# ScalarE writes the high parts of the expert weights, and slot 0's first expert product starts inside the last gate logits

**Profiler page.** One profiled execution on the slowest core, in us unless ns is written; L12 is line 12 of the kernel. 1 busy time (PEld: TensorE's weight loads), 2 busy tenths in 40 slices (PEclk: granted clock), 3 DMA queues, 4 the chain that ended last, 5 costly groups with the idle time before them and its releaser, 6 DMA issues.

```text
span 1042.0 us, 20851 instructions
## 1 busy us (share of the span) xinstructions
PE 993.6 (95%) x6546; PEld 864.9 (83%) x6547; DVE 520.8 (50%) x1142; ACT 347.9 (33%) x651; POOL 457.3 (44%) x379
## 2 busy tenths in 40 slices
PE   4999999999999999999999999999899999999992
PEld 3888888888889899899898998997778888877781
DVE  5788888888846435435344353363413222231211
ACT  3777777777721111211211111112122222221210
POOL 4877887776302002113012021044547667575620
PEclk9999999999999999999999999998999999999997
DMA  7676556672453320200200200066697887878400
GB/s 250 225 242 230 180 179 236 234 261 63 111 181 90 111 61 1 75 17 21 71 0 30 60 0 30 1 242 233 203 361 240 279 268 247 297 247 264 144 32 20
DMA packets 62989, 157.28 MB, mean 151 GB/s; under 512 B 11102, under 2 KB 23518, under 8 KB 58720
## 3 DMA queue, kind: packets, MB, share of 16 engines
q1 hardware_dynamic: 43216, 80.35, 24.6%
q0 software_dynamic: 16992, 71.33, 18.9%
q10 hardware_dynamic: 2736, 5.00, 1.7%
HBM read 139.78 MB, written 18.19 MB: 152 GB/s over the span
## 4 chain that ended last, share of the span: by engine, by line
PE 72%; DMA 9%; issue 6%; POOL 2%; POOLq 2%; DVE 2%; ACT 1%; SPq 1%; DVEq 0%; ACTq 0%
PE psum L796 20%; PE psum L804 18%; PE psum L708 8%; PE psum L740 8%; DMA w_sb<-w_experts 7%; PE psum L722 7%; PE psum L947 4%; PE psum L927 4%; PE psum L865 1%; POOLq L656 1%; POOL w_sb L612 1%; DMA routed<-pad_rows 1%; PE psum L857 1%; POOL out L651 1%; PE psum L937 0%
## 5 line engine op out<-in xcount | busy, mean ns | idle before, releaser
L612 POOL TENSOR_TENSOR w_sb<-w_raw,w_sb 128x1024 f32 (+1 forms) x64 | 151.4, 2390 | 98.8 <-DMA w_sb<-w_experts 73.1
L1250 DVE TENSOR_TENSOR g<-psum,tanh 128x384 f32<-128x384 f32 x96 | 53.4, 557 | 204.9 <-ACT tanh L1049 204.9
L1049 ACT ACTIVATE tanh<-psum 128x384 f32<-128x384 f32 x96 | 47.2, 492 | 280.2 <-PE psum L796 280.2
L796 PE MATMUL psum<-x_hi,win_hi 128*128 128x384 f32 x384 | 132.4, 345 | 0.0
L796 PE MATMUL psum<-x_hi,win_lo 128*128 128x384 f32 x384 | 129.2, 336 | 0.0
L796 PE MATMUL psum<-x_lo,win_hi 128*128 128x384 f32 x384 | 128.9, 336 | 0.0
L927 PE MATMUL psum<-w_sb,xt_hi 128*128 (+1 forms) x368 | 120.3, 408 | 6.4 <-DVE xt_lo L1357 2.5
L991 ACT ACTIVATE prob<-psum,negmax 128x576 f32<-128x576 f32 x144 | 101.2, 740 | 57.1 <-DVE negmax L1162 57.1
L947 PE MATMUL psum<-w_sb,ht_hi 128*128 (+1 forms) x368 | 115.7, 395 | 4.5 <-DVE ht_lo L1363 3.3
L1179 DVE SCALAR_TENSOR_TENSOR prob<-psum,thr,prob 128x576 f32<-128x576 f32 x144 | 112.0, 815 | 13.2 <-ACT prob L991 4.8
L708 PE MATMUL psum<-klo,qst 128*128 128x288 f32 x320 | 102.1, 338 | 16.8 <-DVE qst L1214 12.4
(11 more groups left out here) (160 smaller groups left out, 1744.3 us busy)
## 6 DMA issues: line engine op xcount, KB each, us to landing
w_raw<-w_experts SPq DMA_DIRECT2D x64, 512.0 KB, 4.2
w_sb<-w_experts POOLq DMA_DIRECT2D x32, 1024.0 KB, 8.3
raw<-qk SPq DMA_DIRECT2D x16, 640.0 KB, 4.4
khi<-qk POOLq DMA_DIRECT2D x16, 640.0 KB, 6.9
qst<-qk POOLq DMA_DIRECT2D x16, 576.0 KB, 8.4
xr<-routed ACTq DMA_DIRECT2D x19, 257.0 KB, 5.0
raw<-q_packed SPq DMA_DIRECT2D x16, 288.0 KB, 6.2
x_t<-xpair SPq DMA_DIRECT2D x16, 288.0 KB, 2.2
```

What stands on the lines that cost most here:

```text
L612: pool.tensor_tensor(w_sb[:, columns(o + EW, CH)], raw_part[:, n * CH:n * CH + CH], w_sb[:, columns(o, CH)], ALU.subtract).then_inc(wlo_re ...
L796: last = pe.matmul(hps[f % 2], w[:, o:o + P], x[:, c, :], start=c == 0 and n == 0, stop=c == DC - 1 and n == 2)
```

**Timings so far.**

| what | value |
| --- | --- |
| median of three runs (lowest, highest) | 1043.72 us (1040.44, 1046.17) |
| the profiled execution, its span | 1043.61 us, 1042.0 us |
| granted TensorE clock, mean of the span | 0.989 |
| TensorE busy, in all | 993.6 us (95%) |
| TensorE busy in 800 to 820, 820 to 840, ... 900 to 920 us | 20.00 us of 20 in each |
| TensorE busy in 720:740, 740:760, 760:780 us | 16.70, 18.39, 18.77 us of 20 |
| TensorE busy in 920:940, 960:980, 1000:1020 us | 17.86, 18.56, 18.34 us of 20 |
| granted clock in 720:740 and 940:960 us | 0.83 and 0.92 (1.00 in the other stretches from 600 to 1020) |
| TensorE's waits after 680 us | for ht_lo 3.3 us (3 times, one of 1.66 at 1016.7), for xt_lo 2.5, for a low part of weights by GpSimd 2.1, nothing shown 2.9, rows 0.7 |
| ScalarE and GpSimd busy from 800 to 920 us | 27.54 and 82.78 us of 120 |
| row loads that SyncE issues for slots 2 and 3 | at 741.4 and 756.9 us |
| ScalarE's first row load (slot 4), after all pads | at 757.0 us |
| last product's end, last scatter's start | 1024.14 us, 1025.98 us |

**Reference program.**

```python
x = attention(q, k, v)                       # 4 x 8 heads, 576 tokens, scores under max - tau masked
x = (h - tanh(h)) @ w_out                    # h = x @ w_in, 2304 tokens, 512 -> 2048 -> 512
logits = x @ w_gate                          # 8 experts
e_idx = argmax(logits)                       # one expert for each token
gate_w = softmax(logits)[e_idx]
eom = sigmoid(x @ w_output_gate)
for e in range(8):
    mask = e_idx == e
    h = maximum(x[mask] @ w1[e], 0.0)        # 512 -> 1024
    ye = h @ w2[e]                           # 1024 -> 512
    out[mask] = gate_w * eom * ye
```

**Change tried.** The high parts of the weights that the expert loop loads (experts 2 to 7) are no longer brought by a DMA: ScalarE writes them from the raw part, in four copies of 128x1024 for each half of an expert, after the first row load of a slot and before its h_hi, and the second half one slot later. GpSimd's tile is now wholly inside the test whether the slot is used, and the last wait for the stores is SyncE's. Slot 0's rows are transposed between the last down products of the dense block, and the transposes and logits of its last two thirds stand inside hidden(0). The down product waits for one half of the hidden at a time, and in slots 0 and 1 further transposes stand in its middle. The result of the down product has two PSUM banks. The row load of slot 3 no longer waits for the last pads; three pads are waited for ahead of the row load of slot 2, where it was two.

```diff
@@ -200,10 +200,10 @@
         yps = [psum[:, 2 + j, :] for j in range(BT)]
-        tails = [psum[:, b, :] for b in (5, 0, 1)]
+        tails = [psum[:, b, :] for b in (5, 7, 3)]
         tps, lps, rps = psum[:, 5, :], psum[:, 6, :], psum[:, 7, :]
         h3 = [psum[:, b, :] for b in range(2)]
-        x3, t3, y3 = psum[:, 2, :], [psum[:, 3 + b, :] for b in range(2)], psum[:, 5, :]
+        x3, t3, y3 = psum[:, 2, :], [psum[:, 3 + b, :] for b in range(2)], [psum[:, b, :] for b in (5, 7)]
@@ -228,10 +228,12 @@
         wraw_loaded, whi_loaded = [sems(f"w{n}raw_loaded", PIECES) for n in (1, 2)], [sems(f"w{n}hi_loaded", 2) for n in (1, 2)]
-        wlo_ready = sems("wlo_ready", 2)
+        wlo_ready, whi_made, high_step = sems("wlo_ready", 2), sems("whi_made", 2), sem("high_step")
+        all_stored = sem("all_stored")
         xr_loaded, xt_done, xthi_ready, xtlo_ready, meta_ready = sems("xr_loaded", 2), sem("xt_done"), sem("xthi_ready"), sem("xtlo_ready"), sem("meta_ready")
         h3_done, relu_ready, ht_done, hthi_ready, htlo_ready, y3_done = sem("h3_done"), sem("relu_ready"), sem("ht_done"), sem("hthi_ready"), sem("htlo_ready"), sem("y3_done")
-        y_scaled, yout_ready, y_stored = sem("y_scaled"), sem("yout_ready"), sems("y_stored", 2)
+        y3_half = sem("y3_half")
+        ytok_ready, yout_ready, y_stored = sem("ytok_ready"), sem("yout_ready"), sems("y_stored", 2)
         scatter_step = sem("scatter_step")
@@ -288,7 +290,7 @@
-        FIRST_PADS = 2
+        FIRST_PADS = 3
         X_PARTS, QK_PARTS = 6, 32
@@ -418,7 +420,7 @@
             sp.wait_ge(pads_known, 1)
-            for e in range(FIRST_PADS + 1):
+            for e in range(FIRST_PADS):
                 pad(e)
@@ -426,16 +428,19 @@
             load_rows(sp, 2, 0)
-            for e in range(FIRST_PADS + 1, E):
-                pad(e)
-            sp.wait_ge(pads_stored[1], 16 * (E - FIRST_PADS))
             sp.wait_ge(meta_ready, 2)
...
             load_rows(sp, 3, 1)
+            for e in range(FIRST_PADS, E):
+                pad(e)
             load_raw(1, 1, w2_raw, None)
...
                 load_raw(e, 1, w2_raw, 1)
+            stored = [sp.value_load(table[0:1, T_OUT + s:T_OUT + s + 1], min_val=16, max_val=16 * SLOTS) for s in range(2)]
+            for s in range(2):
+                sp.wait_ge(y_stored[s], stored[s])
+                sp.sem_inc(all_stored, 1)
@@ -605,9 +610,12 @@
                 for n in pieces:
-                    if n % (PIECES // 2) == 0:
-                        pool.wait_ge(whi_loaded[part][n // (PIECES // 2)], 16 * e + 16)
-                    pool.wait_ge(wraw_loaded[part][n], 16 * e + 16)
+                    if isinstance(e, int):
+                        if n % (PIECES // 2) == 0:
+                            pool.wait_ge(whi_loaded[part][n // (PIECES // 2)], 16 * e + 16)
+                        pool.wait_ge(wraw_loaded[part][n], 16 * e + 16)
+                    else:
+                        pool.wait_ge(whi_made[part], PIECES * e + n + 1)
                     o = s * EH + (2 * part * EW + n * CH)
@@ -657,34 +665,22 @@
-                incoming = taken(i)
-                with pool.If(incoming > 0):
-                    pool.wait_ge(h3_done, 2 * i + 2)
-                    load_hi(incoming, incoming % 2, 0)
-                if s is not None:
-                    with pool.If(used > i - 1):
-                        scatter_out(i - 1, s)
+                with pool.If(used > i - 1):
+                    scatter_out(i - 1, s)
+                    incoming = taken(i)
+                    with pool.If(incoming > 0):
+                        split_lo(incoming, incoming % 2, 0)
                     half_in = taken(i - 1)
                     with pool.If(half_in > 0):
-                        pool.wait_ge(y3_done, i)
-                        load_hi(half_in, half_in % 2, 1)
-                with pool.If(incoming > 0):
-                    split_lo(incoming, incoming % 2, 0)
-                if s is not None:
-                    with pool.If(half_in > 0):
                         split_lo(half_in, half_in % 2, 1)
...
             used = pool.value_load(table[0:1, T_USED:T_USED + 1], min_val=E, max_val=SLOTS)
-            tile(0, None)
             with pool.Fori(0, (SLOTS - 1) // 2) as j:
...
                 scatter_out(SLOTS - 1, 0)
-            stored = [pool.value_load(table[0:1, T_OUT + s:T_OUT + s + 1], min_val=16, max_val=16 * SLOTS) for s in range(2)]
-            for s in range(2):
-                pool.wait_ge(y_stored[s], stored[s])
@@ -841,13 +837,17 @@
                     transpose_y(k, 0, tails[0], True)
+                    transpose_x(0, 0)
                 last_down(k, 2)
                 if closing:
+                    pe.wait_ge(slot_ready, k)
                     transpose_y(k, 1, tails[1], True)
                     logits(k, 0)
-                    transpose_y(k, 2, tails[2], True)
-                    logits(k, 1)
-                    logits(k, 2)
+
+            def last_logits():
+
+                logits(BLOCKS - 1, 1)
+                logits(BLOCKS - 1, 2)
@@ -892,12 +892,6 @@
-            tokens_block(0, 0, True)
-            with pe.Fori(0, (BLOCKS - 1) // 2) as j:
-                tokens_block(2 * j + 1, 1, False)
-                tokens_block(2 * j + 2, 0, False)
-            tokens_block(BLOCKS - 1, 1, False, closing=True)
-
             def expert(i, part):
@@ -916,7 +910,7 @@
-            def expert_hidden(i):
+            def expert_hidden(i, between={}):
                 w = expert(i, 0)
@@ -926,10 +920,13 @@
                                              start=c == 0 and n == 0, stop=c == DC - 1 and n == 2)
-                    last.then_inc(h3_done, 1)
-
-            def transpose_h(i):
-                for b in range(EF // BANK):
+                        if c == DC - 1:
+                            last.then_inc(h3_done, 1)
+                        if (b, c) in between:
+                            between[b, c]()
+
+            def transpose_h(i, halves=range(EF // BANK)):
+                for b in halves:
                     pe.wait_ge(relu_ready, 2 * i + b + 1)
@@ -937,31 +934,40 @@
-            def expert_down(i):
+            def expert_down(i, r, halfway=None):
                 w = expert(i, 1)
-                pe.wait_ge(htlo_ready, 2 * i + 2)
-                wait(pe, y_scaled, i)
+                wait(pe, yout_ready, i - 1)
                 for f in range(EC):
+                    if f % (EC // 2) == 0:
+                        pe.wait_ge(htlo_ready, 2 * i + 1 + f // (EC // 2))
                     o = w + (2 * EW + f * D)
                     for n, (h, lo) in enumerate(((ht_hi, 0), (ht_hi, EW), (ht_lo, 0))):
-                        last = pe.matmul(y3, h[:, f * P:f * P + P], w_sb[:, columns(o + lo, D)],
+                        last = pe.matmul(y3[r], h[:, f * P:f * P + P], w_sb[:, columns(o + lo, D)],
                                          start=f == 0 and n == 0, stop=f == EC - 1 and n == 2)
+                    if f == EC // 2 - 1:
+                        last.then_inc(y3_half, 1)
+                        if halfway is not None:
+                            halfway()
                 last.then_inc(y3_done, 1)
-            transpose_x(0, 0)
-            expert_hidden(0)
+            tokens_block(0, 0, True)
+            with pe.Fori(0, (BLOCKS - 1) // 2) as j:
+                tokens_block(2 * j + 1, 1, False)
+                tokens_block(2 * j + 2, 0, False)
+            tokens_block(BLOCKS - 1, 1, False, closing=True)
+
+            expert_hidden(0, {(0, 1): lambda: transpose_y(BLOCKS - 1, 2, tails[2], True), (0, DC - 1): last_logits})
+            transpose_x(1, 1)
+            transpose_h(0)
             ranks(BLOCKS - 1)
...
             pe.matmul(lps[:, 0:E], ones[:, :], counts[:, BT, :], start=True, stop=True).then_inc(total_done, 1)
-            transpose_x(1, 1)
-            transpose_h(0)
             expert_hidden(1)
-            expert_down(0)
-            transpose_h(1)
+            transpose_h(1, (0,))
+            expert_down(0, 0, lambda: transpose_h(1, (1,)))
+            pe.wait_ge(slot_ready, BLOCKS)
+            expert_down(1, 1, lambda: transpose_x(2, 0))
             pe.wait_ge(table_ready, 2)
-            pe.wait_ge(slot_ready, BLOCKS)
-            transpose_x(2, 0)
-            expert_down(1)
             used = pe.value_load(table[0:1, T_USED:T_USED + 1], min_val=E, max_val=SLOTS)
@@ -974,11 +980,11 @@
                     with pe.If(used > i - 1):
-                        expert_down(i - 1)
+                        expert_down(i - 1, 1 - s)
                     with pe.If(used > i):
...
             with pe.If(used > SLOTS - 1):
-                expert_down(SLOTS - 1)
+                expert_down(SLOTS - 1, (SLOTS - 1) % 2)
@@ -1059,6 +1065,8 @@
                         copy_yt(k, j - 1, tails[j - 1])
+                    if closing and j == 1:
+                        x_hi_part(0)
                 if closing:
```

(77 more changed lines are left out.)

**Forecast.** TensorE was taken to bound the kernel after 717 us; terms of -5, -2, -2.5, -4 and +3 us were summed to about -10 us, giving 1034 us, range 1027 to 1041; faster by over 0.5%: 0.75.

**Effect.** About level: a run takes 0.43% less time than it did.

The changed kernel takes 1039.55 us (median of eight runs, 1038.17 to 1041.11), against 1043.85 us before (1040.44 to 1046.81). The ratio is 0.9957, with a 95% interval of 0.9938 to 0.9976: about 0.43% faster, 4.3 us, where 10 were forecast. The profiled execution took 1039.53 us, with a span of 1037.9 us against 1042.0.

What follows compares the result with a forecast made beforehand.

Steps and rivals of the forecast that it cites:

- The handover: First expert product near 718.7 us, not 723.00: 4 to 5 us; waits before hidden(1) and down(1): about 1 us each.
- ScalarE's cost at the start: At expert 2, ScalarE waits for all pads and late raw pieces, slot 2's relu and h_hi behind: 2 to 3 us lost.
- The loop over the later slots: TensorE felt 2.1 us of GpSimd's waits for high parts and perhaps 1 us of lower clock: 2.5 us gained.
- The end: GpSimd's table reads for skipped slots, until 1032.5 us, go; the end waits for the store only: about 4 us gained.
- ScalarE in the steady loop: Four copies of 1024 columns, estimated 4.8 us per half, fit just ahead of h_hi in a slot's 12.4 us.
- The way to 1050 us: Strongest opposite case: late ScalarE stalls TensorE about 2.5 us at each of six experts, clock falls; slower had chance 0.06.

**Why the prediction was right on two gains and wrong on the sum.**

**The main cause.** The forecast was 10 us and the change gave 4.3. By the profiles it gains 18.7 us in three stretches (6.9 at the handover from the dense block, 6.7 in the later slots, 5.1 at the end) and gives 13.9 back in slots 2 to 4. There ScalarE, which works in order, stands behind two waits on DMAs. The first is for the pads, the rows that fill up each expert's last tile in the routed buffer; the kernel before has it too, and it swallows the earlier start: hidden(2) to hidden(3), the first products of slots 2 and 3, lie 15.5 us apart instead of 8.9. The second is new, and it is the part that the change need not have lost: ScalarE's four copies of expert 2's high part stand in front of slot 2's h_hi (the high part of the transposed hidden, without which down(2) cannot start) and wait for raw pieces (the weights as DMA brings them, before rounding) that land until about 770 us. With h_hi moved ahead of them and nothing else, the kernel took 1033.92 us instead of 1039.55. With ScalarE's copies taken out and the DMAs put back it took 1033.95. Taking the copies away gains no more than moving them, so it is their place at the start, not their work, that costs the 5.6 us.

**How those 5.6 us come about.** The late h_hi makes VectorE late, so that its capture of slot 4's rows (a copy of two columns, token number and gate weight, which stands in front of the low part that hidden(4) needs) falls into GpSimd's next row of four subtractions and lasts 6.68 us there. TensorE waits 0.58 and 2.26 us and runs hidden(4) partly at the low clock (1.2 instead of 2.4 GHz; 7.2 us instead of 5.7). With the capture written as a reduce of the same values, and the copies left where they were, it took 0.15 us there and the kernel 1035.3 us: 4.25 of the 5.6 us by the medians, 3.5 of 5.6 by the profiles' stretch from hidden(2) to hidden(5), so most of the loss goes through the capture; the runs (1035.09 to 1038.54) do not fix the share more closely. The Trainium skill, page "SBUF — State Buffer", section "Who interferes with whom", has this: VectorE's copies can enter a mode that needs a port pair shared with GpSimd, whoever comes second is fully blocked, and a tensor_reduce on this chip never contends. The trace agrees on who is blocked, with 6.68 against 0.15 us beside the same row of subtractions; how long the block lasts is another matter (last section).

**The handover, forecast at 4 to 5 us and 2 more: right, and then swallowed.** hidden(2) started 6.9 us earlier, counted from the first transpose of the dense block's output. But slot 2's relu stood behind ScalarE's wait for all pads, and the pads did not come earlier: SyncE issued the last five from 742.72 us (742.54 before), and slot 4's row load, which follows their landing, came at 759.37 us (757.0 before). TensorE reached the relu earlier and waited 6.63 us, then ran hidden(3) at the low clock: it started that product at 762.76 us before and 763.17 after. Moving the pads' wait behind the relu gained only 0.9 us, which is within the noise, since slot 4's rows wait for the pads too: TensorE then waited 5.1 us for the rows and 6.3 for h_lo, the low part of slot 2's hidden. With h_hi(2) moved ahead of the copies as well, 3.4 us for the rows were left (1033.07 us). Whether earlier pads, or a wait for only those pads that slot 4 needs, would free the gain was not tried. Nor was it tried what the raw pieces, now issued right behind the pads, do to the pads' landing.

**ScalarE's cost at the start, charged at 2 to 3 us: this is the step that failed.** I had named both waits, pads and raw pieces, with the relu and h_hi behind them, but charged 2 to 3 us for them. From hidden(2) to hidden(5) the kernel after takes 13.9 us more than before, 6.6 of them up to hidden(3) and 7.3 behind it. The waits there are 10.2 us against 1.6, 8.6 more; the low clock makes up most of the rest, 2.5 us in hidden(3) (8.2 instead of 5.7), 1.6 in hidden(4), 0.9 in eight transposes (1.97 instead of 1.04). I set no price on the clock, and none on the fact that a TensorE which comes 7 us sooner to a fixed landing time waits 7 us longer.

**The loop over the later slots, forecast at 2.5 us: 6.7 in the profiles, for another reason.** I gave the gain to ScalarE's high parts. With the DMAs put back, the way from hidden(5) to TensorE's end took as long (229.88 us against 229.79, and 236.53 before), so the copies are not needed for it. What went are waits for late weights and for h_lo (5.5 us before, 1.1 after, which still stands at the last slot) and the lower clock behind the first of them. TensorE's own lateness in the changed kernel (hidden(5) at 795.33 us instead of 787.60) is not needed for that: with the pads' wait and h_hi(2) both moved, hidden(5) started at 788.41 us and the loop took 229.77. What fits the times is that SyncE issues the raw pieces from 747.90 us on and no more from 757.37, but that was not isolated. The kernel before also varies there: the same wait for a low part was 2.1 us in one profile and 6.1 in another with that code. That this term came out 4 us above its forecast is luck, and it hides part of the miss: with 2.5 us there, next to nothing would have been left of the gain.

**The end, forecast at 4 us: right.** From TensorE's end to the span's end 5.1 us went. With only GpSimd's tile moved inside the test whether the slot is used, so that skipped slots read nothing of the table, the kernel before lost 5.4 us there and took 1038.65 us instead of 1043.66, as much as the whole change.

**ScalarE in the steady loop: right.** Four copies were estimated at 4.8 us and take 3.90 when their pieces are in; from 800 to 1000 us TensorE is busy without a gap. The way to 1050 us, a stall at each of six experts, came true for expert 2 alone.

**The range** of 1027 to 1041 us held the 1039.55; the terms add up to -10.5, which was rounded to -10; the likeliest time of 1034 us and the chance of 0.75 for more than 0.5% did not fit a gain of 0.43%.

**What to carry to other kernels.**

Before an earlier start is counted as a gain, look for the next wait that ends at a fixed time, such as a DMA's landing: here TensorE came 7 us sooner and waited 7 us longer, and its clock fell on top. When an in-order engine gets new work, let what the bottleneck waits for go first; here one line moved up was worth 5.6 us of 1039.6. A small VectorE copy that TensorE waits for should be kept out of a row of GpSimd's subtractions, or be written as a reduce (0.15 us here instead of 6.68). And on the engine that finishes last, everything that serves a skipped slot belongs inside the test that skips it: table reads for skipped slots held the end for 5 us.

**What the runs showed of the hardware.**

- A VectorE copy of 128x2 f32 took up to 9.59 us beside GpSimd's subtractions of 2.35 us each, a reduce of the same columns at most 0.155 us. Of the four longest copies of the changed kernel only the first, of 6.68 us, cost TensorE a wait; the three of 9.5 to 9.6 us cost it none.
- The copy did not always slip in between two subtractions. In the changed kernel one that began at 773.85 us lasted until the fourth ended at 780.5, through the rest of the second and all of the third and fourth. In the kernel before, and with the high parts by DMA again, the longest were 2.30 and 2.15 us, about one subtraction; in the kernel before with GpSimd's tile inside the test one took 3.72 us, the rest of one subtraction and the whole next. The Trainium skill, page "SBUF — State Buffer", section "Who interferes with whom", speaks of a block for the whole of one instruction; the measured one was longer, and what decides between the two was not found.
- A copy of 128x1024 by ScalarE, SBUF to SBUF, takes 1.04 to 1.06 us, and a row of four 3.90 us, 0.98 each.
